# Attention and two mixtures of experts: the first head's cumulative sums made on two partitions, and a reordered prologue

**Trace summary.** How to read it: one execution, slowest core, us unless ns; L and a number is a source line. 1 busy time by engine, 2 the same in 40 slices (tenths; PEclk the granted TensorE clock), 3 DMA queues, 4 the chain that set the end, 5 groups by cost and what they waited for, 6 DMA issues and landing times.

```text
span 903.6 us, 16352 instructions
## 1 busy us (share of the span) xinstructions
PE 862.4 (95%) x5025; PEld 709.3 (79%) x5026; DVE 575.3 (64%) x1723; ACT 403.8 (45%) x708; POOL 293.9 (33%) x459
## 2 busy tenths in 40 slices
PE   6999999999997899999999999969999999999995
PEld 5788777777776788888888888858888888888884
DVE  7777888888876576757487767536652264425643
ACT  2455645646652553535265535205551254324541
POOL 7344455345435422233133222222122121122120
PEclk7999999999999999999999999989999999999998
DMA  4334444544522854334265544306652162516100
GB/s 133 95 103 128 128 123 131 152 141 126 169 63 72 296 172 170 124 129 160 98 206 172 169 156 136 113 26 227 217 187 95 35 226 69 189 41 223 46 26 23
DMA packets 59244, 119.63 MB, mean 132 GB/s; under 512 B 11934, under 2 KB 20638, under 8 KB 59204
## 3 DMA queue, kind: packets, MB, share of 16 engines
q1 hardware_dynamic: 49620, 96.93, 33.2%
q0 software_dynamic: 9440, 22.18, 7.5%
q10 hardware_dynamic: 144, 0.04, 0.0%
HBM read 104.13 MB, written 17.99 MB: 135 GB/s over the span
## 4 chain that ended last, share of the span: by engine, by line
PE 80%; DVE 11%; DMA 3%; issue 3%; SPq 1%; POOL 1%; ACT 0%; POOLq 0%; DVEq 0%; ACTq 0%
PE ps L636 27%; PE ps L607 26%; PE ps L445 8%; PE ps L432 5%; PE ps L440 4%; DVE ps L868 3%; PE ps L450 2%; PE ps L403 2%; PE ps L415 2%; PE ps L416 1%; PE ps L404 1%; DVE kA L840 1%; DMA k_raw<-in_k 1%; DVE kA L828 1%; DVE hot L1029 1%
## 5 line engine op out<-in xcount | busy, mean ns | idle before, releaser
L1089 DVE TENSOR_TENSOR wlo<-stage,whi 128x1024 fp32r<-128x1024 f32 x136 | 160.0, 1221 | 31.8 <-ACT whi L703 30.3
L703 ACT CAST whi<-stage 128x1024 fp32r<-128x1024 f32 x136 | 133.6, 1057 | 0.0
L768 ACT ACTIVATE h_s<-ps 128x512 f32<-128x512 f32 x44 | 26.3, 598 | 219.9 <-PE ps L607 219.9
L432 PE MATMUL ps<-probT,v_s 128*65 128x448 f32 (+4 forms) x384 | 103.3, 391 | 3.5 <-POOL probT L1299 3.4
L636 PE MATMUL ps<-whi,hT_hi 128*128 128x512 f32 x352 | 99.5, 404 | 0.0
L636 PE MATMUL ps<-whi,hT_lo 128*128 128x512 f32 x352 | 99.1, 403 | 0.0
L607 PE MATMUL ps<-whi,xT_hi 128*128 128x512 f32 x352 | 94.9, 392 | 3.0 <-DVE xT_lo L1195 3.0
L607 PE MATMUL ps<-whi,xT_lo 128*128 128x512 f32 x352 | 95.2, 392 | 0.0
L636 PE MATMUL ps<-wlo,hT_hi 128*128 128x512 f32 x352 | 95.0, 392 | 0.0
L607 PE MATMUL ps<-wlo,xT_hi 128*128 128x512 f32 x352 | 94.9, 392 | 0.0
L868 DVE CUSTOM_DVE_ANT_0 ps<-ps,maskf 128x576 f32<-128x576 f32 (+4 forms) x160 | 75.3, 510 | 20.6 <-PE ps L404 19.2
(11 more groups left out here) (223 smaller groups left out, 1626.6 us busy)
## 6 DMA issues: line engine op xcount, KB each, us to landing
stage<-in_moe_w SPq DMA_DIRECT2D x128, 512.0 KB, 4.3
q_raw<-in_q SPq DMA_DIRECT2D x64, 144.0 KB, 3.0
k_raw<-in_k SPq DMA_DIRECT2D x64, 144.0 KB, 3.1
v_s<-in_v SPq DMA_DIRECT2D x32, 162.5 KB, 2.3
x<-o_rows SPq DMA_DIRECT2D x8, 512.0 KB, 3.9
kB<-cum_hl SPq DMA_DIRECT2D x64, 2.2 KB, 1.7
table<-entry POOLq DMA_INDIRECT x44, 2.5
table<-tinit SPq DMA_DIRECT2D x2, 288.0 KB
```

What stands on the lines that cost most here:

```text
L432: mm = pe.matmul(ps[0:D + 1, OT_AT + lo:OT_AT + hi], v_s[h % 3][:, t, :], probT[:, col:col + hi - lo], start=(t == 0), stop=(t == QT - 1 o ...
L703: act.copy(whi[b][:, c, :], stage[:, c, :]).then_inc(w_hi[c], 1)
L768: act.activation(h_s[:, 0:512], h_ps[0], ACT.Relu).then_inc(h_relu[0], 1)
L1089: dve.tensor_tensor(wlo[b][:, c, :], stage[:, c, :], whi[b][:, c, :].bitcast(F32), ALU.subtract).then_inc(w_lo[c], 1)
```

**Starting point.**

- median of 3 runs: 909.42 us (907.18 to 910.24)
- span of the profiled execution: 903.6 us
- TensorE busy: 862.4 us, 95% of the span
- VectorE busy: 575.3 us, 64%
- ScalarE busy: 403.8 us, 45%
- GpSimd busy: 293.9 us, 33%
- chain that ended last: TensorE 80%, VectorE 11%, DMA 3%, issue 3%
- TensorE busy, first of 40 slices: 6 tenths; granted clock 7 tenths

**Computes.**

```python
scores = scale * np.matmul(q, k.transpose(0, 1, 3, 2))
log_f = np.log(np.clip(f, 0.0001, 1.0))
cum = np.cumsum(log_f, axis=-1)
scores = np.where(causal, -1000000000.0, scores + cum[:, :, :, None] - cum[:, :, None, :])
attn = softmax(scores); x = rows of attn @ v            # (2304, 512)
# _moe_ref: route by cosine with expert_emb / tau, then one expert per row
out[mask] = gate_w[mask, None] * (np.maximum(x[mask] @ w1[e], 0.0) @ w2[e])
# _moe2_ref: the same on that result, routed by x @ w_gate
```

**Modification.** The clip, logarithm and scan run on 34 partitions: two more rows of `f`, both head 0's, are loaded by ScalarE's queue into partitions 32 and 33. ScalarE copies the sums of these two into fp32r, and multiplies them by 0 and 1; one VectorE operation with a sign of 1 and -1 then writes leading part and rest directly into the two rows of `kB[0]`, without the DMA of head 0. Head 0's q is loaded on ScalarE's queue, its k first on SyncE's. ScalarE instead of VectorE casts head 0's k. Constants are set at other places, fewer rows of `qB` and `kB` are cleared, the split for all 32 heads comes later, and `rest_q(1)` moves behind `rest_k(1)`. The first `warm_up` is 44 matmuls instead of 56, the second, of 28, is gone, and the small matmul on the expert embeddings moves behind the first two `by_key` tiles.

```diff
@@ -23,6 +23,7 @@
     B, H, D, S = q_t.shape
     E, DM, FF = w1a.shape
     HEADS = B * H
+    ALL = HEADS + 2
     TOK = B * S
     NRT = TOK // P
     QT = (S + P - 1) // P
@@ -129,7 +130,8 @@
         def asb(name, shape, dt=F32):
             return attention.enter_context(nc.sbuf_tensor(name, shape, dt))
 
-        cum_hl = asb("cum_hl", [HEADS, 2, S], F32R)
+        cum_hl = asb("cum_hl", [ALL, 2, S], F32R)
+        sign = asb("sign", [ALL, 1])
         q_raw = [asb(f"q_raw{a}", [2 * D, S]) for a in range(2)]
         k_raw = [asb(f"k_raw{a}", [2 * D, S]) for a in range(2)]
         v_s = [asb(f"v_s{a}", [P, QT, D + 1]) for a in range(3)]
@@ -151,9 +153,8 @@
         i_emb = asb("i_emb", [D + 1, H, BW])
         sq_j = asb("sq_j", [P, QT, D])
 
-        cum, logf, ones_row = o_rows[1][0:HEADS, 0:2].rearrange("p t c -> p (t c)")[:, 0:S], \
-            o_rows[1][0:HEADS, 2:4].rearrange("p t c -> p (t c)")[:, 0:S], \
-            o_rows[0][0:HEADS, 0:2].rearrange("p t c -> p (t c)")[:, 0:S]
+        cum, logf, ones_row, cum_low = (o_rows[a][0:ALL, t:t + 2].rearrange("p t c -> p (t c)")[:, 0:S]
+                                        for a, t in ((1, 0), (1, 2), (0, 0), (0, 2)))
         emb_s = asb("emb_s", [D, H, E])
         emb_q = asb("emb_q", [D, H, E])
         ones_d = asb("ones_d", [D, P])
@@ -204,6 +205,7 @@
         yT_ps = ps[:, 6 * 512:7 * 512]
 
         s_pool, s_dve, s_f, s_ins, s_init, s_ln = (sem(n) for n in ("s_pool", "s_dve", "s_f", "s_ins", "s_init", "s_ln"))
+        s_scan, s_parts = sem("s_scan"), sem("s_parts")
         s_cum, s_const, s_embq, s_embn, s_embt = (sem(n) for n in ("s_cum", "s_const", "s_embq", "s_embn", "s_embt"))
         held = sem("held")
@@ -284,7 +286,7 @@
 
         @block.sync
         def _(sp):
-            sp.dma_start(logf, f_h).then_inc(s_f, 16)
+            sp.dma_start(logf[0:HEADS, :], f_h).then_inc(s_f, 16)
 
             def load_qk(h):
                 a = h % 2
@@ -320,13 +322,12 @@
                              o_rows[b % 2][:, 0:FT, cols]).then_inc(x1_stored, 16)
                 sp.dma_start(x1[b * S + FT * P:(b + 1) * S, cols], o_rows[b % 2][0:LR, FT, cols]).then_inc(x1_stored, 16)
 
-            load_qk(0)
+            for side in range(2):
+                sp.dma_start(k_raw[0][side * D:(side + 1) * D, :], k_h[0]).then_inc(k_in[0], 16)
+            load_qk(1)
             load_v(0)
-            load_qk(1)
             sp.dma_start(emb_s[:].rearrange("d h e -> d (h e)"), emb_t).then_inc(s_ins, 16)
-            sp.wait_ge(s_dve, 1)
             sp.wait_ge(s_cum, 1)
-            load_c(0)
             sp.wait_ge(s_pool, 2)
             load_c(1)
             sp.dma_start(tau_s[:], tau).then_inc(s_ins, 16)
@@ -349,7 +350,7 @@
                         sp.wait_ge(pv_done, h)
                     load_v(h + 2)
                 if h == 0:
-                    sp.wait_ge(s_const, 1)
+                    sp.wait_ge(s_const, 2)
                     sp.dma_start(x1[TOK:TOK + 1, :], zrow[:]).then_inc(s_init, 16)
                     sp.dma_start(y1[TOK:TOK + 1, :], zrow[:]).then_inc(s_init, 16)
                     sp.wait_ge(s_pool, 4)
@@ -482,7 +483,7 @@
 
             pe.wait_ge(s_pool, 1)
             pe.wait_ge(s_dve, 1)
-            warm_up(WARM_UP, 6)
+            warm_up(WARM_UP - 12, 6)
             operands(0)
             for j, read in ((4, None), (3, None), (2, 1), (1, None), (0, 2)):
                 if read is not None:
@@ -491,9 +492,6 @@
             pe.wait_ge(s_const, 1)
             pe.wait_ge(mins_done, QT)
             minima_row(0)
-            pe.wait_ge(s_embq, 1)
-            pe.matmul(en_ps, ones_d[:], emb_q[:].rearrange("d h e -> d (h e)"), start=True, stop=True).then_inc(s_embt, 1)
-            warm_up(WARM_UP // 2, 6)
 
             for h in range(HEADS):
                 n = h + 1
@@ -503,6 +501,10 @@
                     pe.wait_ge(exps_done, QT * h)
                 by_key(h, 0)
                 by_key(h, 1)
+                if h == 0:
+                    pe.wait_ge(s_embq, 1)
+                    pe.matmul(en_ps, ones_d[:], emb_q[:].rearrange("d h e -> d (h e)"), start=True,
+                              stop=True).then_inc(s_embt, 1)
                 if more:
                     operands(n)
                     by_query(n, 4)
@@ -655,6 +657,11 @@
 
         @block.scalar
         def _(act):
+            for side in range(2):
+                act.dma_start(logf[HEADS + side:HEADS + side + 1, :], f_h[0:1]).then_inc(s_f, 16)
+            for side in range(2):
+                act.dma_start(q_raw[0][side * D:(side + 1) * D, :], q_h[0]).then_inc(q_in[0], 16)
+
             act.wait_ge(s_ln, 1)
             act.activation(logf, logf, ACT.Ln).then_inc(s_ln, 1)
@@ -703,8 +710,13 @@
                 act.copy(whi[b][:, c, :], stage[:, c, :]).then_inc(w_hi[c], 1)
 
             leading_q(0)
-            act.wait_ge(s_ln, 2)
-            act.activation(sq_j[0:HEADS, 0, 0:1], logf[:, 0:1], ACT.Exp)
+            act.wait_ge(k_in[0], 32)
+            act.wait_ge(s_dve, 1)
+            act.copy(kA[0][:, 0:S], k_raw[0][:]).then_inc(k_hi, 1)
+            act.wait_ge(s_scan, 1)
+            act.copy(cum_hl[HEADS:ALL, 0, :], cum[HEADS:ALL, :])
+            act.mul(cum_low[HEADS:ALL, :], cum[HEADS:ALL, :], ident[HEADS:ALL, HEADS + 1:ALL]).then_inc(s_parts, 1)
+            act.activation(sq_j[0:HEADS, 0, 0:1], logf[0:HEADS, 0:1], ACT.Exp)
             leading_q(1)
             row_in(0)
@@ -809,16 +821,21 @@
                         linked[0] += 1
                 dve.wait_ge(dch, chain[0].get() if chain else linked[0])
 
-            link(dve.memset(qB[0][D:P, :].bitcast(F32), 0.0), dve.memset(kB[0][D:P, :].bitcast(F32), 0.0))
-            dve.memset(qB[0][CUM:CUM + 2, :].bitcast(F32), 1.0)
+            dve.memset(kB[0][CUM:ROW, :].bitcast(F32), 0.0)
             dve.memset(kB[0][ROW:ROW + 1, :].bitcast(F32), -1.0)
             dve.memset(kA[0][:, S:SP_].bitcast(F32), 0.0)
-            dve.memset(kB[0][0:D, S:SP_].bitcast(F32), 0.0).then_inc(s_dve, 1)
-
-            link(dve.memset(ones_row, 1.0))
-            dve.wait_ge(s_f, 16)
+            dve.memset(kB[0][0:D, S:SP_].bitcast(F32), 0.0)
+            dve.memset(qB[0][CUM:ROW, :].bitcast(F32), 1.0).then_inc(s_dve, 1)
+
+            dve.wait_ge(s_f, 48)
             link(dve.tensor_scalar(logf, logf, 0.0001, 1.0, ALU.max, ALU.min))
             dve.sem_inc(s_ln, 1)
+            dve.memset(ones_row, 1.0)
+            dve.memset(smin[:].bitcast(F32), 0.0)
+            dve.wait_ge(s_pool, 1)
+            dve.tensor_scalar(sign[HEADS:ALL, :], ident[HEADS:ALL, HEADS + 1:ALL], -2.0, 1.0, ALU.mult, ALU.add)
+            link(dve.tensor_copy(identr[:], ident[:]))
+            dve.sem_inc(s_const, 1)
 
             def leading_k(h):
@@ -840,23 +857,17 @@
                 dve.tensor_tensor(kA[h % 3][0:D, 0:S], k_raw[h % 2][0:D, :], kB[h % 3][0:D, 0:S].bitcast(F32),
                                   ALU.subtract).then_inc(k_lo, 1)
 
-            leading_k(0)
             dve.wait_ge(s_ln, 2)
             link(dve.tensor_tensor_scan(cum, ones_row, logf, 0.0, ALU.mult, ALU.add))
-            link(dve.tensor_copy(cum_hl[:, 0, :], cum))
-            dve.tensor_tensor(cum_hl[:, 1, :], cum, cum_hl[:, 0, :].bitcast(F32), ALU.subtract).then_inc(s_cum, 1)
+            dve.sem_inc(s_scan, 1)
             rest_q(0)
             rest_k(0)
+            dve.wait_ge(s_parts, 1)
+            dve.scalar_tensor_tensor(out=kB[0][CUM:CUM + 2, 0:S], in0=cum_hl[HEADS:ALL, 0, :].bitcast(F32),
+                                     scalar=sign[HEADS:ALL, 0:1], in1=cum_low[HEADS:ALL, :], op0=ALU.mult,
+                                     op1=ALU.add).then_inc(c_in[0], 32)
             leading_k(1)
-            dve.wait_ge(s_pool, 1)
-            dve.memset(smin[:].bitcast(F32), 0.0)
-            dve.memset(o_t[:, S:SP_], 0.0)
-            dve.memset(probT[:, PT_AT[QT - 1]:], 0.0)
-            dve.memset(half[:], 0.5)
-            dve.memset(zrow[:], 0.0)
-            dve.tensor_copy(iota8[:], iota_i[:])
-            link(dve.tensor_copy(identr[:], ident[:]))
-            dve.sem_inc(s_const, 1)
+            link(dve.tensor_copy(cum_hl[0:HEADS, 0, :], cum[0:HEADS, :]))
 
             def mins(h, j):
@@ -873,6 +884,12 @@
                 dve.wait_ge(s_ins, 48)
                 dve.memset(ones_d[:], 1.0)
                 dve.tensor_tensor(emb_q[:], emb_s[:], emb_s[:], ALU.mult).then_inc(s_embq, 1)
+                dve.memset(o_t[:, S:SP_], 0.0)
+                dve.memset(probT[:, PT_AT[QT - 1]:], 0.0)
+                dve.memset(half[:], 0.5)
+                dve.tensor_copy(iota8[:], iota_i[:])
+                link(dve.memset(zrow[:], 0.0))
+                dve.sem_inc(s_const, 1)
                 for m in range(2):
                     dve.memset(scum[m][:], 0.0)
                 link(dve.memset(i_emb[D:D + 1, :, :], 0.0), dve.memset(pad_row[:], 0.0))
@@ -892,12 +909,14 @@
                 dve.sem_inc(s_embn, 1)
 
```

(9 more changed lines are left out.)

**Estimate beforehand.** Latency of a serial chain was taken to bound the first 23 us, TensorE the rest from about 34 us. About 6 us won at by_key(0) shrank to 3.2 at head 1's first minimum, giving 906.0 us, range 902.7 to 909.2.

**Effect.** The kernel needs nearly the same time, 0.24% more.

The changed kernel takes 910.22 us (median of 22 runs, 908.76 to 911.59). The kernel before, timed beside it 22 times, takes 907.84 us (903.82 to 910.24). The ratio is 1.0024, 95% interval 1.0014 to 1.0034: slower by 0.24%, or 2.2 us (the medians lie 2.4 apart), where 906.0 was forecast. The execution profiled after has a span of 907.4 us and a time of its own of 909.01 us; its span is 3.8 us longer than that of the execution profiled before, so single traces show more than the medians do.

The account below looks back on a forecast made before the run.

Parts of the forecast that it names:

- head 0's first tile by key: Head 0's by_key(0), also freed of 28 fillers (3.10 us): to start about 6 us earlier, near 16 us.
- VectorE's cast of k, the split and the DMA: Before the first score matmul: taken off the chain, at 0.90 us, 0.76 (split's second half), and 0.6 issue plus 1.74 flight.
- the three operations put in their place: Before the first score matmul: a copy and a multiplication on ScalarE and one VectorE operation, estimated at 0.75 us each.
- the first score matmul: End of the shortened prologue chain: to start near 10 us instead of 13.
- From there the order of work is the old one: After head 1's first minimum: order unchanged, so the gain is about 3.2 us, up to 5.5 if head 2's load comes sooner.
- head 1's first minimum: Start of head 1, behind VectorE's work on head 2's k and the embeddings: near 21.2 us instead of 24.39.
- head 2's load: On SyncE, behind the later split of the other heads: issued about 1 us later than 14.85 us, landing near 20.7.
- the half pace without fillers: TensorE's gaps hold the low clock through head 1 or longer, 7.5 us per head, 912.5 us; chance of slower 0.08.

**Why the prediction was wrong.**

**The outcome and its main cause.** The changed kernel is slower by 0.24% (910.22 against 907.84 us; interval 0.14 to 0.34%). In the executions profiled it starts head 0's first tile by key 5.0 us earlier (17.16 against 22.19 us), and brings head 1's row of minima 1.9 us later (30.20 against 28.30). The main cause is the order of work inside head 0. The loads of the gate weights and of head 2 are issued behind the split of the other heads' sums, which ends at 14.1 us and not at 10.5, and GpSimd's power of the embeddings' norms, which stands ahead of head 2's k and of the first causal masks in both programs, now runs inside head 0 and holds these up; this leaves TensorE idle for 1.5 us in a stretch in which its matmuls run at half pace (288 columns in 0.24 us, not 0.13), and that stretch lasts to about 30 us. When only these loads were issued earlier and only this power was moved behind the masks, with no filler put back, the changed kernel took 906.70 us (ratio to the kernel before 0.9990, 0.9973 to 1.0007), and head 1's row came at 26.81 us; all of its 12 executions (up to 908.22 us) were shorter than the shortest of the changed kernel's 22 (908.76). With the loads earlier and the power left where it was, the kernel took 909.05 us (908.10 to 912.04): the power's place alone is worth 2.35 us in the medians.

**What was right: the prologue itself.** The prediction took VectorE's cast of k, the split and the DMA off the chain. This held, and the three operations put in their place, guessed at 0.75 us each, took 0.67 and 0.77 us on ScalarE and 0.82 on VectorE. The gain was sized too well all the same: the first score matmul came at 11.1 us, not 10, and head 0's first tile by key at 17.2 us, not 16. Head 0's q landed only at 6.7 us, and behind it the chain of waits runs through two copies on GpSimd (1.25 and 0.62 us), which the prediction's sum does not have.

**The step that failed first: "From there the order of work is the old one."** The prediction let head 1's first minimum carry the gain on. That minimum came at 22.70 us, 1.7 us before the old one and not the 3.2 of the sum; head 2's load was issued 2.3 us later than before (17.11 against 14.85 us), not the 1 us of the sum, and its k landed at 22.3 us, not at 20.7. But from there to head 1's row it took 7.5 us, against 3.9 before. The prediction had looked at SyncE's and VectorE's queues and not at GpSimd's. There the power ran from 20.29 to 22.29 us in the kernel before, while TensorE worked through its fillers (19.3 to 22.4 us); in the changed kernel it took 1.74 us and ended at 22.8 us with the copy of k (0.66 us) and the masks behind it, and TensorE's next matmul had waited since 22.4. The late k would have held them nearly as long: VectorE's cast of it ended at 22.78 us. Moving the power behind the masks, in a kernel with fillers and early loads, was worth 1.5 us at head 1's row (25.73 against 27.21 us), and in the kernel with early loads alone 1.3 us (26.81 against 28.07). The Trainium skill, TensorE: Matmul & The Clock Gate, section "Architectural detail", says that GpSimd's queue is strictly first in, first out on each of its cores. These rows agree: the power, the copy and the masks started at 21.09, 22.85 and 23.47 us, in the order of the program.

**The step that was named and priced too low: the clock.** The prediction gave the half pace without fillers as the way to a slower kernel, and a chance of 0.08. The half pace came, until about 30 us instead of 23.2. Its price for that, 912.5 us, does not follow from the terms given: 906.0 and 7.5 us for one head make 913.5. The mechanism was only partly the one named, too. The kernel before without its second lot of fillers also ran head 0 at half pace, until 25.3 us, and took 906.46 us (ratio 0.9982, 0.9964 to 1.0000): there the fillers had cost at least what they gave. In the changed kernel the 28 fillers put back brought head 1's row from 30.20 to 27.69 us, and the time to 908.52 us (0.9990 to 1.0037), which is not resolved. Half pace and idle time go together: with TensorE idle for 1.5 us near 23 us the full pace came at about 30 us; with the loads earlier and the wait at 0.56 us it came at 26.5, and with the power later as well and no wait at 24.6. That the wait itself put the turn off is the likely reading of these three. But with 56 first fillers and a wait of 1.48 us the turn came at 33.4, so its moment also depends on something else, and that reading is not shown.

**The loads alone.** A tempting story is that the late loads explain it all. With only the loads issued earlier the kernel took 909.05 us, ratio 1.0025 (1.0008 to 1.0043), though head 1's row came at 28.07 us, even before the old 28.30. Of this story the part on the time falls.

**What stays open.** With the first lot of fillers back at 56 instead of 44 and nothing else changed, eight of twelve executions took 905.57 to 907.66 us, less than any of the changed kernel, and four took 910.88 to 912.16. The profiled one is of the four, with head 1's row at 30.36 us. So the shorter first lot may have a part in the loss as well; how large is not known.

Positions in head 1 and times do not go one to one. The changed kernel was 1.3 us late at head 18's row, 1.9 at head 31's and 3.2 at the first expert's matmul. The 0.6 us within attention are not explained. The rest goes with stretches at half pace between attention and the first expert: the records of the kernel before have one of 3.4 us there, at 289.5 us; those of the changed one have two, at 279.3 and 293.0 us. Which execution gets how many of them is not explained. It may be a reason for the spread of 9 us between runs of one kernel (903.82 to 912.74 for the kernel before, over all sessions); with one trace of each kernel this is a guess. How much of the 2.2 us is this part can't be told from single traces.

**What to carry to other kernels.**

When work is taken off a start-up chain, follow every in-order queue that feeds the next stage, also those of engines that were never on the chain: an operation of 1.7 us that hid behind fillers became the wait. Fillers hide more than the clock; take them out only together with a look at what ran beside them. When fillers go, look at the whole spread of the times as well as at one trace: with 12 fillers put back the times fell into two groups, and the trace was of one of them. And price a gain where the steady rhythm begins, not at the first event that moves: 5.0 us won at head 0's first tile by key were 1.9 us lost one head later.

**What the runs showed of the hardware.**

- The column of the granted clock stood at 1.00 up to 30 us in the changed kernel, while 288 columns took 0.24 us, half the pace of 0.13 us that came later. The distance of equal matmuls shows the clock where that column does not.
- The turn to the full pace is no fixed point. The 56 first fillers of the kernel before, from 4.24 us, took 5.78 us and turned at about 9.6; in the kernel that only leaves out the second lot, the same 56 took 5.15 us. The 44 fillers from 3.64 us of the changed kernel were followed by score matmuls at half pace (288 columns each 0.24 us from 11.5 us). With the same 44, and the 28 fillers put back behind the row of minima, they ran at full pace (each 0.13 us from 11.3 us). The 28 fillers from 16.23 us there brought the full pace at 19.5; in the kernel before it came at 23.2 us, 0.8 us after the end of the 28 fillers from 19.26. Once reached, it was lost again at 10.9 to 13.0 us, by the granted clock, in the seven traces that show it, among the waits for operands and minima.
- A GpSimd power over 128x8 elements took 1.68 to 2.18 us in these kernels, 2.6 to 3.3 times as long as its cast of 64x576 elements beside it (0.65 to 0.66 us).
